# Query and key rows handed to an attention kernel already transposed

**Profile.** The page is one execution under the profiler, slowest core; times in us unless marked ns, Lnnn a source line. Parts: engine busy times, 40 slices in busy tenths (PEclk is TensorE's granted clock), DMA queues, the critical chain, the costliest instruction groups (busy, mean ns, idle before and its releaser), DMA issues.

```text
span 660.4 us, 9309 instructions
## 1 busy us (share of the span) xinstructions
PE 643.4 (97%) x3550; PEld 577.9 (88%) x3550; DVE 352.8 (53%) x478; ACT 320.0 (48%) x463; POOL 245.1 (37%) x201
## 2 busy tenths in 40 slices
PE   7899999999999999999999999999999998999996
PEld 7699999999999998888888888888888788999995
DVE  5888778787888752446432222223234335666551
ACT  3477777777777776544434223343233321433330
POOL 5145587777777789036040000000000238121111
PEclk9999999999999999999999999999999978999998
DMA  6753666766654404323003000006455339999000
GB/s 146 183 127 86 148 150 148 160 165 159 159 132 109 108 6 150 105 80 95 1 1 127 1 1 0 1 21 234 159 174 182 124 132 339 398 361 336 23 12 25
DMA packets 68350, 83.68 MB, mean 127 GB/s; under 512 B 34262, under 2 KB 44502, under 8 KB 68306
## 3 DMA queue, kind: packets, MB, share of 16 engines
q1 hardware_dynamic: 65298, 78.65, 40.0%
q0 software_dynamic: 1280, 3.65, 1.6%
q10 hardware_dynamic: 1728, 0.79, 0.5%
HBM read 56.64 MB, written 8.44 MB: 99 GB/s over the span
## 4 chain that ended last, share of the span: by engine, by line
PE 94%; DVE 2%; DMA 1%; ACT 1%; issue 1%; POOL 0%; POOLq 0%; DVEq 0%; ACTq 0%
PE banks L1317 20%; PE banks L1325 20%; PE banks L1468 9%; PE banks L1489 7%; PE banks L1277 5%; PE banks L1278 5%; PE banks L1279 5%; PE banks L1244 5%; PE banks L1261 5%; PE banks L1262 5%; PE banks L1225 2%; PE banks L1357 2%; PE banks L1232 1%; DVE row_max L899 1%; PE banks L1347 1%
## 5 line engine op out<-in xcount | busy, mean ns | idle before, releaser
L1064 DVE SCALAR_TENSOR_TENSOR g<-exp_min_h,banks 128x512 f32<-128x512 f32 x48 | 33.0, 687 | 180.4 <-ACT exp_min_h L804 180.4
L550 POOL TENSOR_TENSOR probs_lo<-probs,probs_hi 128x768 fp32r<-128x768 f32 x64 | 108.0, 1705 | 53.0 <-ACT probs_hi L720 52.7
L1317 PE MATMUL banks<-x_hi,w_split 128*128 128x512 f32 x384 | 126.1, 389 | 0.0
L1325 PE MATMUL banks<-w_split,g_hi 128*128 128x512 f32 x384 | 119.8, 393 | 0.0
L801 ACT ACTIVATE exp_min_h<-banks 128x512 f32<-128x512 f32 x48 | 28.7, 598 | 168.6 <-PE banks L1317 168.6
L899 DVE TENSOR_REDUCE row_max<-banks 128x1 f32<-128x768 f32 x96 | 88.9, 954 | 28.8 <-PE banks L1244 28.7
L712 ACT ACTIVATE probs<-banks 128x768 f32<-128x768 f32 x96 | 77.6, 808 | 55.0 <-PE banks L1262 54.8
L1317 PEld LDWEIGHTS banks<-x_hi,w_split 128*128 128x128 f32 x384 | 72.1, 188 | 14.9
L1325 PEld LDWEIGHTS banks<-w_split,g_hi 128*128 128x128 f32 x384 | 71.0, 188 | 14.5 <-DVE g_lo L963 0.5
L720 ACT ACTIVATE probs_hi<-probs 128x768 fp32r<-128x768 f32 x96 | 80.7, 842 | 0.0
L1325 PE MATMUL banks<-w_split,g_lo 128*128 128x512 f32 x192 | 74.8, 390 | 0.0
(11 more groups left out here) (172 smaller groups left out, 1086.7 us busy)
## 6 DMA issues: line engine op xcount, KB each, us to landing
expert_w<-in_moe_w SPq DMA_DIRECT2D x32, 1024.0 KB, 7.3
w_raw<-in_moe_w_in SPq DMA_DIRECT2D x16, 256.0 KB, 4.4
w_raw<-in_moe_w_out SPq DMA_DIRECT2D x16, 256.0 KB, 4.8
qk_nat<-in_q SPq DMA_DIRECT2D x16, 192.0 KB, 4.3
v_nat<-in_v SPq DMA_DIRECT2D x16, 192.0 KB, 4.4
q_lo_hi_T<-qk_hi_T SPq DMA_DIRECT2D x16, 192.0 KB, 3.7
q_lo_hi_T<-qk_lo_T SPq DMA_DIRECT2D x16, 192.0 KB, 4.2
rden_rows<-den_rows SPq DMA_DIRECT2D x8, 384.0 KB
```

The source lines that it names most:

```text
L550: pool.tensor_tensor(p_lo[:, n % RING, :, 0:HALF], probs[:, n % RING, :].rearrange("p (b n) -> p b n", b=2), p_hi[:, n % RING, :, 0:HALF]. ...
L1317: mm = pe.matmul(banks[:, g % 2, 0:BN], w, x, start=(c == 0 and i == 0), stop=(c == KC - 1 and i == 2))
L1325: mm = pe.matmul(banks[:, 2 + t, :], g, W[:, j, part, :], start=(j == 0 and i == 0), stop=(j == FT - 1 and i == 2))
```

**Timings so far.**

| what | value |
|---|---|
| median of 3 runs | 662.24 us (661.42 to 664.02) |
| the profiled execution's span | 660.4 us |
| PE busy | 643.4 us (97%) |
| DVE busy | 352.8 us (53%) |
| ACT busy | 320.0 us (48%) |
| POOL busy | 245.1 us (37%) |
| share of PE in the chain that ended last | 94% |
| granted clock of PE, in 40 slices | 9 or more tenths of full speed in all but two slices late in the span |

**Task.**

```python
def _attn_ref(q, k, v, proj):          # q, k, v: (2, 8, 768, 64), proj: (64, 6)
    q_bits = (np.einsum('bhsd,dk->bhsk', q, proj) > 0).astype(np.int64)
    k_bits = (np.einsum('bhsd,dk->bhsk', k, proj) > 0).astype(np.int64)
    mask = bucket(q_bits)[:, :, :, None] == bucket(k_bits)[:, :, None, :]
    scores = scale * np.matmul(q, k.transpose(0, 1, 3, 2))
    scores = np.where(mask, scores, -1000000000.0)
    scores = scores - np.max(scores, axis=-1, keepdims=True)
    attn = np.exp(scores)
    attn = attn / (np.sum(attn, axis=-1, keepdims=True) + 1e-09)
    return np.matmul(attn, v).astype(np.float32)

def reference(...):
    x = attention output, (1536, 512)
    x = elu(x @ w_in) @ w_out          # (512, 2048), (2048, 512)
    return gated mixture of 8 experts on x, added to x
```

**Modification.** The host's layout step hands over one array `qk_t`, per head 128 rows by 768 columns, with the 64 dimensions of q above the 64 of k and the columns in the order in which the `T` unit left them. The loads go straight into a 128x768 tile `qk_T` in SBUF. The `T` units are gone, with their semaphore and their places in the turn of the PSUM banks; ACT and DVE read `qk_T` where they read PSUM. The tile is given back to the loads by the subtraction on DVE (`lo_done`) rather than by the transposes (`tq_done`). The unused products before the first head become 14 ahead of `BITS` and 9 ahead of the first `MAX`, where there were 8 ahead of `T`, 8 ahead of `BITS` and 8 ahead of that `MAX`.

```diff
--- before.py
+++ after.py
@@ -63,16 +63,15 @@
 
 
     a, b = h + 1, h + 2
-    plan = [[[], [("MAX", a, 0)], [("T", b, 0)]], [[], [("MAX", a, 1)], [("MAX", a, 2)]],
+    plan = [[[], [("MAX", a, 0)], []], [[], [("MAX", a, 1)], [("MAX", a, 2)]],
             [[], [("MAX", a, 3)], [("MAX", a, 4)]], [[], [("MAX", a, 5)], []],
             [[("BITS", b, 0), ("MAX_T", a, 0)], [], []], [[], [], []]][s]
     return [[x for x in part if x[1] < HEADS] for part in plan]
 
 
-FIRST_UNITS = [("T", 0, 0), ("BITS", 0, 0), ("T", 1, 0)] + [("MAX", 0, t) for t in range(QT)] + \
-              [("MAX_T", 0, 0), ("BITS", 1, 0)]
-
-IDLE_WORK = {("T", 0, 0): 8, ("BITS", 0, 0): 8, ("MAX", 0, 0): 8}
+FIRST_UNITS = [("BITS", 0, 0)] + [("MAX", 0, t) for t in range(QT)] + [("MAX_T", 0, 0), ("BITS", 1, 0)]
+
+IDLE_WORK = {("BITS", 0, 0): 14, ("MAX", 0, 0): 9}
 IDLE_WORK.update({("MAX", 0, t): 2 for t in range(1, QT)})
 IDLE_WORK["MAX_T", 0, 0] = 4
 
@@ -84,7 +83,7 @@
 PSUM_AT = {x: n for n, x in enumerate(PSUM_ORDER)}
 
 
-def build(nc, q, k, v, proj, w_in, w_out, w_skip, w_gate, w1, w2, out, y_rows):
+def build(nc, qk_t, v, proj, w_in, w_out, w_skip, w_gate, w1, w2, out, y_rows):
     ctx = ExitStack()
     with ctx:
         place = {"at": 16512}
@@ -111,7 +110,7 @@
         XT, XT_at, _ = sb("attn_T", [P, KC, TOKENS], F32)
         free_at = place["at"]
 
-        qk_nat = [sb(f"qk_nat{u}", [P, QT, 2, D], F32)[0] for u in range(2)]
+        qk_T = [sb(f"qk_T{u}", [P, S], F32)[0] for u in range(2)]
         hi = sb("qk_hi_T", [P, S], F32R)[0]
         lo = sb("qk_lo_T", [P, S], F32R)[0]
         p_hi = sb("probs_hi", [P, RING, 2, WIDE], F32R)[0]
@@ -230,7 +229,7 @@
 
         names += "const_loaded gates_loaded const_step const_ready rows_ready proj_step proj_high proj_ready table_in consts2 row_step".split()
 
-        names += "first_rows tq_done hi_done lo_done pj_done bits_done m_done max_done mx_ready mt_done neg_done".split()
+        names += "first_rows hi_done lo_done pj_done bits_done m_done max_done mx_ready mt_done neg_done".split()
 
         names += "v_high v_ready st_done exp_done p_hi_ready p_lo_dve p_lo_pool pv_done eps_ready od_ready".split()
 
@@ -257,8 +256,6 @@
         gathered = [sem(f"rows_gathered{i}") for i in range(EXPERTS)]
         scattered = [sem(f"rows_scattered{i}") for i in range(2)]
 
-        q_h = q.rearrange("b h (p t) d -> (b h) p t d", t=QT)
-        k_h = k.rearrange("b h (p t) d -> (b h) p t d", t=QT)
         v_h = v.rearrange("b h (p t) d -> (b h) p t d", t=QT)
         w_in_v = w_in.rearrange("(c p) (j f) -> j p c f", p=P, f=P)
         w_out_v = w_out.rearrange("(j p) n -> j p n", p=P)
@@ -281,7 +278,7 @@
 
         def consumed(kind, h, i):
 
-            signal, count = {"T": ("lo_done", h + 1), "BITS": ("bits_done", h + 1),
+            signal, count = {"BITS": ("bits_done", h + 1),
                              "MAX": ("max_done", QT * h + i + 1), "MAX_T": ("neg_done", h + 1),
                              "SCORES": ("exp_done", QT * h + i + 1)}[kind]
             return s_[signal], count
@@ -330,9 +327,9 @@
         def _(sp):
             def load_qk(h):
                 if h >= 2:
-                    sp.wait_ge(s_["tq_done"], h - 1)
-                for i, x in enumerate((q_h, k_h) if h >= 2 else (q_h,)):
-                    sp.dma_start(qk_nat[h % 2][:, :, i, :], x[h]).then_inc(qk_loaded[h % 2], 16)
+                    sp.wait_ge(s_["lo_done"], h - 1)
+                rows = slice(0, P if h >= 2 else D)
+                sp.dma_start(qk_T[h % 2][rows, :], qk_t[h][rows, :]).then_inc(qk_loaded[h % 2], 16)
 
             def load_v(h):
                 if h >= 2:
@@ -686,14 +683,13 @@
         def _(act):
             def round_qk(h):
 
-                act.wait_ge(s_["tq_done"], h + 1)
+                act.wait_ge(qk_loaded[h % 2], 32 if h < 2 else 16 * (h // 2 + 2))
                 if h:
                     act.wait_ge(*copied(h - 1))
                 if h == 1:
                     act.wait_ge(s_["first_rows"], 2)
                     act.wait_ge(s_["pj_done"], h)
-                act.activation(hi[:, :].rearrange("p (b n) -> p b n", b=2), psum("T", h, 0), ACT.Copy)\
-                    .then_inc(s_["hi_done"], 1)
+                act.activation(hi[:, :], qk_T[h % 2][:, :], ACT.Copy).then_inc(s_["hi_done"], 1)
 
             def high_of_v(h):
 
@@ -732,7 +728,7 @@
                                bias=eps_sum[:, h % 2:h % 2 + 1]).then_inc(s_["od_ready"], 1)
 
             for h in range(2):
-                act.dma_start(qk_nat[h][:, :, 1, :], k_h[h]).then_inc(qk_loaded[h], 16)
+                act.dma_start(qk_T[h][D:P, :], qk_t[h][D:P, :]).then_inc(qk_loaded[h], 16)
             act.wait_ge(s_["const_ready"], 1)
             act.activation(table[:, :], thr[:, :], ACT.Copy).then_inc(s_["table_in"], 1)
 
@@ -874,8 +870,7 @@
                 if h:
                     dve.wait_ge(*copied(h - 1))
                     dve.wait_ge(s_["pj_done"], h)
-                dve.tensor_tensor(lo[:, :].rearrange("p (b n) -> p b n", b=2), psum("T", h, 0),
-                                  hi[:, :].rearrange("p (b n) -> p b n", b=2).bitcast(F32), ALU.subtract)\
+                dve.tensor_tensor(lo[:, :], qk_T[h % 2][:, :], hi[:, :].bitcast(F32), ALU.subtract)\
                     .then_inc(s_["lo_done"], 1)
 
             def bits(h):
@@ -1219,13 +1214,7 @@
             def prepare(kind, h, i):
 
                 to = take(kind, h, i)
-                if kind == "T":
-                    pe.wait_ge(qk_loaded[h % 2], 32 * (h // 2 + 1))
-                    for t in range(QT):
-                        mm = pe.transpose(to[:, t // 3, t % 3 * P:t % 3 * P + P],
-                                          qk_nat[h % 2][:, t, :, :].rearrange("p a d -> p (a d)"), ident[:, :])
-                    mm.then_inc(s_["tq_done"], 1)
-                elif kind == "BITS":
+                if kind == "BITS":
                     pe.wait_ge(s_["lo_done"], h + 1)
                     for b in range(2):
                         half = slice(b * HALF, b * HALF + HALF)
@@ -1518,7 +1507,7 @@
             over_further(pe, further)
 
 
-_INS = ["q", "k", "v", "proj", "moe_w_in", "moe_w_out", "moe2_w_skip", "moe2_w_gate", "moe2_w1", "moe2_w2"]
+_INS = ["qk_t", "v", "proj", "moe_w_in", "moe_w_out", "moe2_w_skip", "moe2_w_gate", "moe2_w1", "moe2_w2"]
 
 
 def kernel(**inputs):
@@ -1528,6 +1517,8 @@
 
     nc = bacc.Bacc("TRN2", target_bir_lowering=False, num_devices=1)
     arrays, args = {}, []
+    inputs["qk_t"] = np.concatenate([inputs[x].reshape(HEADS, P, QT, D).transpose(0, 3, 2, 1).reshape(HEADS, D, S)
+                                     for x in ("q", "k")], axis=1)
     for name in _INS:
         a = np.ascontiguousarray(inputs[name])
         arrays[f"in_{name}"] = a
```

**Predicted.** PE was taken to bound the attention; 9.2 us of transposes plus 1 us at the start made 10.2 us saved, with about 1 us lost again to short PE waits, giving 653.0 us, range 649.5 to 657.0 us.

**After the run.** The edit hardly moved the run time (+0.35%).

The changed kernel takes 664.81 us (median of 7 runs, 662.88 to 666.94) against 662.05 us of the kernel before (7 runs, 661.42 to 664.12): a ratio of 1.0035, with a 95% interval from 1.0018 to 1.0051. It is slower by about a third of a per cent; 653.0 us was predicted.

The account below looks back on a forecast made before the run.

Parts of the forecast that it names:

- What bounds the attention: Attention, 90 to 200 us: PE is the limit, busy 59.91 of 60.00 us, so only work taken from PE shortens it.
- the term of 9.2 us: Between the products of a head: fourteen removed units of six transposes, each holding the chain for 0.66 us, save 9.2 us.
- The start: Before the first head: the first transpose unit costs 1.29 us, the unused products stay; a gain of 1 us.
- the roundings cost no more from SBUF than from PSUM: Subtraction of q and k: no added cost from SBUF, as similar subtractions take 949 ns (SBUF) and 958 ns (one in PSUM).
- DVE at 85% gives back 1 us: Heads shortened to 13.3 us: DVE about 85% busy, about 1 us of gain returns as short PE waits.
- The strongest way to the other side: Attention: DVE and ACT can't follow PE, later tile release delays loads; about 663 us, chance 0.03 for slower.

**Why the prediction was wrong.**

**Main cause.** The change moved an operand of a DVE subtraction from PSUM to SBUF, where it shuts out GpSimd's work and is shut out by it. The subtraction took 957 to 960 ns from PSUM in every head, also with GpSimd at work; from SBUF it took 1508 ns in the mean and up to 2076 ns. One such place in the kernel before (start, duration, engine, line; GpSimd's row is three instructions in a row):

```profile
128.72 0.96 DVE L877 TENSOR_TENSOR qk_lo_T<-banks,qk_hi_T 128x768 fp32r<-128x768 f32 x1 [1.07 <-ACT qk_hi_T L695]
...
126.85 5.06 POOL L550 TENSOR_TENSOR probs_lo<-probs,probs_hi 128x768 fp32r<-128x768 f32 x3
```

With both operands in SBUF, DVE and GpSimd fell behind, DVE's other two-operand instructions came to stand beside GpSimd's multiplications, and PE got 9.3 us of new waits on DVE for the 9.2 us of transposes that it lost. With the subtraction replaced by a fill that reads nothing, the changed kernel took 654.52 us and the kernel before, with the same fill, 662.05 us. So the subtraction from SBUF cost 10.3 us against the fill (664.81 to 654.52 us). It cost that much only in the shorter head: with six idle transposes a head put back on PE and the subtraction still reading SBUF the kernel took 664.82 us, 2.8 us above 662.05 us.

**What bounds the attention: right, until the change.** PE was busy 59.91 of 60 us there at full granted clock. With the subtraction out of the way the saving showed: 7.5 us. So the term of 9.2 us (fourteen units of six transposes at 0.66 us) was a fair size, and not where the forecast broke; two heads of the changed kernel between 52 and 81 us, before PE's waits set in, took 13.9 us each instead of 14.7 us. (The forecast put a head at about 14 us before and 13.3 us after, 0.6 to 0.7 us too short; its sum doesn't hang on that.)

**The start: right.** The forecast put a gain of 1 us on it; the first subtraction starts 0.75 us earlier (7.93 instead of 8.68 us).

**The step that failed: the roundings cost no more from SBUF than from PSUM.** The forecast put the move of the operand at nothing; the subtraction went from 958 to 1508 ns, and 10.3 us of the kernel's time hung on it. The step rested on the mean of another DVE subtraction with both operands in SBUF, 949 ns. That mean came from places in the head where GpSimd stood still or was just finishing (at most 0.2 us side by side in 29 of 32); the program's order had kept the two apart. In the trace of before the exception could be seen at the end of the attention. The timeline there (start, duration, engine, line):

```profile
248.72 3.65 DVE L922 TENSOR_TENSOR probs_lo<-probs,probs_hi 128x768 fp32r<-128x768 f32 x2 [6.20 <-ACT probs_hi L720]
...
246.49 3.35 POOL L550 TENSOR_TENSOR probs_lo<-probs,probs_hi 128x768 fp32r<-128x768 f32 x2
249.82 1.75 POOL L582 TENSOR_SCALAR x_hi<-attn_T 128x1024 fp32r<-128x1024 f32 x1
251.65 1.88 POOL L585 TENSOR_TENSOR x_lo<-attn_T,x_hi 128x512 fp32r<-128x512 f32 x1
```

Two of the same subtractions take 3.65 us there instead of 1.9 us, with GpSimd at work beside them. The Trainium skill has this rule on the page "SBUF — State Buffer", section "Who interferes with whom": a DVE instruction with two inputs in SBUF contends with a GpSimd instruction that reads SBUF, and whichever is first holds the shared port to its end. This trace agrees (949 ns alone, about 1.8 us beside GpSimd), and so does the subtraction from PSUM that met no wait.

**The step after it: DVE at 85% gives back 1 us.** The forecast expected DVE to be about 85% busy in the shorter head, and PE to lose about 1 us of the gain in short waits for it. DVE was 85% and 90% busy in the two windows (51.22 of 60 us, 44.96 of 50 us), so the number was near, but busy share was the wrong measure. PE's waits on DVE came to 9.3 us. DVE's lateness came in lumps: of the five heads from 80 to 220 us in which GpSimd multiplies by the inverse denominators, three took 16.6 to 17.0 us (from one subtraction of q and k to the next), against about 14.8 us before, and two 14.9 us. At the ninth head the subtraction of the changed kernel started at 110.2 us, 3.7 us ahead of the kernel before; at the sixteenth, with these multiplications under way, at 220.1 us, 2.5 us behind. The timeline of the changed kernel in one such head:

```profile
114.89 3.85 POOL L568 TENSOR_TENSOR attn_T<-o_and_den,rden_rows 64x768 f32<-64x768 f32 x2
...
116.89 1.87 DVE L901 SCALAR_TENSOR_TENSOR row_max_pad<-row_max 128x6 f32<-128x6 f32 x1
...
118.69 3.32 DVE L917 TENSOR_TENSOR probs_lo<-probs,probs_hi 128x768 fp32r<-128x768 f32 x2
...
119.08 2.12 POOL L547 TENSOR_TENSOR probs_lo<-probs,probs_hi 128x768 fp32r<-128x768 f32 x1 [0.33 <-ACT probs_hi L716]
...
122.04 0.95 DVE L907 TENSOR_TENSOR q_hi_rows_T<-banks,minus_diag 6x768 fp32r<-6x768 f32 x1
...
123.14 0.41 PE L1250 MATMUL banks<-q_lo_hi_T,k_hi_lo_T 128*128 128x384 f32 x1 [1.05 <-DVE q_hi_rows_T L907]
```

A product of six elements a partition takes 1.87 us, since GpSimd's multiplication stands in its way (it took 0.17 us where nothing did). The two low parts behind it take 3.32 us for 1.9, the second of them beside GpSimd's subtraction, and PE waits 1.05 us for the row maxima that come after. With GpSimd's multiplication cut to 8 columns the attention ended 8.2 us earlier; the same cut in the kernel before gave 1.5 us. With the subtraction of q and k cut to 8 columns, and one more row maximum a head for DVE instead, the subtraction still took up to 1.7 us, and yet the kernel took 657.82 us instead of 664.81 us, so DVE's own wait in that instruction is the smaller part of the loss.

**A lower clock on top.** The granted clock fell once in the attention in the profiled execution, after a stretch with long waits of PE; it was 1.00 there in the kernel before. Windows of the changed kernel (start:end, length, busy us and counts of PE, PE weight loads, DVE, ACT, POOL, then granted clock, DMA share, GB/s):

```profile
115.00:120.00 5.00, 4.32 (x25) 3.88 (x25) 4.35 (x5) 3.94 (x6) 4.59 (x3) 1.00 0.82 188
120.00:125.00 5.00, 3.54 (x19) 2.93 (x18) 4.92 (x4) 2.85 (x5) 3.10 (x3) 1.00 0.27 82
125.00:130.00 5.00, 4.72 (x18) 4.75 (x19) 2.79 (x5) 2.86 (x4) 2.41 (x2) 0.66 0.44 89
```

PE was 3.54 of 5.00 us busy, and in the next 5 us the granted clock had a mean of 0.66 of full speed: for 3.3 of them it was at the lower level, 1.2 instead of 2.4 GHz. 5.00 us at 0.66 is 1.7 us of lost work. Each wait costs a little more than it lasts: a product takes 0.34 us in the trace and the next one starts 0.18 us after it, so the product ahead of a wait runs out alone for 0.16 us, which for the 13 waits makes 2.1 us. The sum, an estimate from these numbers, is then -9.2 (transposes) - 0.8 (start) + 9.3 (waits) + 1.7 (clock) + 2.1 (products that run out alone) = +3.1 us, and the attention ended 3.1 us later. That it agrees to the tenth is luck: at the third subtraction of q and k the changed kernel is 0.9 us ahead (25.74 against 26.60 us), where the start and one unit of transposes should have made 1.4 us.

**The strongest way to the other side** was named as DVE and ACT not following PE, at about 663 us, with a chance of 0.03 for a slower kernel. The direction and the time were near (664.81 us), with DVE as the engine, but GpSimd was not in it, and of a later release of the tile to the loads nothing shows: no new wait of PE is on a transfer.

**Not settled.** Without the subtraction, heads after 94 us still take 14.5 us instead of 13.9 us. That other DVE instructions still meet GpSimd fits (the product of row maxima: 662 ns in the mean), but no run took those away. That the larger part of the 10.3 us is GpSimd waiting for DVE, and what follows from that, fits, but no run shows it by itself. Two runs in which ScalarE copied q and k into PSUM (663.34 and 662.93 us) made the subtraction short again and yet gained nothing, since the copy loaded ScalarE and the PSUM turn became a chain of its own; no run shows a form of the change that computes everything and is faster.

**What to carry to other kernels.**

Before an operand of a DVE instruction is moved from PSUM to SBUF, look what GpSimd does in those microseconds: two SBUF operands there can mean that one engine waits until the other's instruction ends, however small its own work is. Don't take the cost of the new form from the mean of a similar instruction without seeing what ran beside it; min, median and max of a line, and the other engine's timeline at the largest, tell more. Work taken from the busiest engine is only worth what the next engines in its order can follow, in each head and not in the mean.

**What the runs showed of the hardware that I had not expected.**

- The wait doesn't scale with the instruction. A DVE subtraction of 128x8 took 168 ns alone and up to 1719 ns beside GpSimd, whose own instruction takes 1.7 us; a 128x6 product took 166 to 1879 ns.
- It goes both ways: GpSimd's subtraction of 128x768 had a mean of 1706 ns before and 1837 ns in the changed kernel (30 to 245 us), with single ones up to 2420 ns (2399 ns before).
- A DVE fill of 128x768 took 698 ns in all 28 cases, whatever GpSimd did.
